# Joint score tile in two equal banks, first operands on two queues, and weight splits in halves

**Profile.** One profiled execution on the slowest core, in us unless ns is written; L12 is line 12 of the kernel. 1 busy time (PEld: TensorE's weight loads), 2 busy tenths in 40 slices (PEclk: granted clock), 3 DMA queues, 4 the chain that ended last, 5 costly groups with the idle time before them and its releaser, 6 DMA issues.

```text
span 1009.4 us, 17176 instructions
## 1 busy us (share of the span) xinstructions
PE 991.1 (98%) x6442; PEld 920.4 (91%) x6442; DVE 488.8 (48%) x1204; ACT 417.3 (41%) x1009; POOL 239.2 (24%) x326
## 2 busy tenths in 40 slices
PE   6999999999999999999999999999999999999998
PEld 3666799999999999999999999999999999999997
DVE  6778877667766776646567443112112112112211
ACT  4657666666655665543344542112112112112111
POOL 7655555444444444336000000000000000000000
PEclk9999999999999999999999999999999999999999
DMA  9333311111111220012013200100000000001001
GB/s 331 138 132 103 106 60 65 64 64 64 64 42 61 64 64 27 1 53 74 2 43 105 84 22 1 32 1 8 24 0 16 16 0 24 7 0 31 0 0 31
DMA packets 23817, 51.04 MB, mean 51 GB/s; under 512 B 2124, under 2 KB 11340, under 8 KB 23752
## 3 DMA queue, kind: packets, MB, share of 16 engines
q1 hardware_dynamic: 23752, 50.19, 15.0%
HBM read 45.30 MB, written 4.87 MB: 50 GB/s over the span
## 4 chain that ended last, share of the span: by engine, by line
PE 93%; DVE 3%; ACT 2%; issue 1%; DMA 0%; DVEq 0%; ACTq 0%
PE ps L615 30%; PE ps L548 20%; PE ps L625 15%; PE ps L563 9%; PE ps L527 4%; PE ps L487 4%; PE ps L473 4%; PE ps L513 4%; PE ps L465 2%; PE ps L503 2%; DVE pT L883 1%; DVE xs L920 1%; DVE probs L865 0%; DVE qb L845 0%; ACT probs L666 0%
## 5 line engine op out<-in xcount | busy, mean ns | idle before, releaser
L615 PE MATMUL ps<-xc,wtile 128*128 128x384 f32 x1728 | 311.1, 336 | 0.0
L615 PEld LDWEIGHTS ps<-xc,wtile 128*128 128x128 f32 x1728 | 301.6, 188 | 5.1
L548 PE MATMUL ps<-xs,wtile 128*128 128x256 f32 x1728 | 228.9, 285 | 2.2 <-DVE xs L920 1.4
L548 PEld LDWEIGHTS ps<-xs,wtile 128*128 128x128 f32 x1728 | 214.2, 190 | 4.2 <-issue 1.6
L1042 DVE TENSOR_TENSOR prod_c<-ps,prod_c 128x384 f32<-128x384 f32 x72 | 40.2, 558 | 293.3 <-PE ps L615 293.3
L625 PE MATMUL ps<-wod,uc 128*128 128x512 f32 x648 | 160.7, 393 | 0.0
L625 PEld LDWEIGHTS ps<-wod,uc 128*128 128x128 f32 x648 | 120.5, 188 | 23.6 <-DVE uc L1045 1.3
L393 POOL TENSOR_SCALAR probs<-probs,row_inv 128x128 f32<-128x128 f32 (+2 forms) x144 | 82.3, 584 | 205.6 <-DVE row_inv L875 205.5
L666 ACT ACTIVATE probs<-probs,row_min 128x128 f32<-128x128 f32 (+2 forms) x144 | 84.1, 585 | 86.5 <-DVE row_min L865 85.8
L563 PE MATMUL ps<-us,w 128*128 128x256 f32 x864 | 115.7, 283 | 1.2 <-DVE us L974 1.2
L563 PEld LDWEIGHTS ps<-us,w 128*128 128x128 f32 x864 | 107.7, 189 | 2.6 <-DVE us L974 1.6
(11 more groups left out here) (80 smaller groups left out, 1024.7 us busy)
## 6 DMA issues: line engine op xcount, KB each, us to landing
qk_raw<-qk SPq DMA_DIRECT2D x32, 608.0 KB, 3.8
w_raw<-w_gv SPq DMA_DIRECT2D x12, 512.0 KB, 3.3
v_raw<-v_l SPq DMA_DIRECT2D x16, 320.0 KB, 4.3
out<-act_T SPq DMA_DIRECT2D x18, 256.0 KB, 2.7
w3T<-w3t SPq DMA_DIRECT2D x8, 512.0 KB, 8.4
w_raw<-w SPq DMA_DIRECT2D x8, 512.0 KB, 4.5
wo_raw<-wo SPq DMA_DIRECT2D x12, 256.0 KB, 2.6
wout<-w_out SPq DMA_DIRECT2D x4, 512.0 KB, 6.2
```

The lines of the kernel that those rows point to most:

```text
L548: mm = pe.matmul(ps[:, up_bank(n), j * CB:(j + 1) * CB], up_w(t, a, j, kt), xs[:, c % 2, b, kt, :], start=(kt == 0 and x == 0), stop=(kt = ...
L615: mm = pe.matmul(ps[:, slot + j, 0:CC], up_w(t, a, j, kt), xc[:, b, kt, :], start=(kt == 0 and x == 0), stop=(kt == KT - 1 and x == 2))
```

**Starting point.**

- time, median of 3 runs: 1012.06 us (1011.4 to 1014.33)
- profiled execution: 1011.94 us, span 1009.4 us
- TensorE busy (matmul): 991.1 us, 98% of the span
- VectorE, ScalarE, GpSimd busy: 488.8, 417.3, 239.2 us
- chain that ended last: TensorE 93%, VectorE 3%, ScalarE 2%
- TensorE busy in the first 10 us: 1.92 us
- DMA share in the first 10 us: 0.80

**Computes.**

```python
scores = scale * q @ k.T + (cum[:, None] - cum[None, :])   # cum = cumsum(log f)
attn = softmax(where(causal, -1e9, scores)) @ v
x = attn as (2304, 512)
x = ((x @ w1) * (x @ w2)) @ w3 @ w_out                      # 512 -> 1024 -> 1024 -> 512
xn = x / sqrt(mean(x * x) + 1e-6) * rms_g
out = (silu(xn @ w_gate) * (xn @ w_val)) @ wo               # 512 -> 1536 -> 512
```

**Change tried.** It has three parts. The joint tile's 576 keys go to two banks of 288 columns and no longer to one of 512 and one of 64. At the start, the first head's rows and its decay rows are issued by ScalarE's queue, the first operand of `w3 @ w_out` is loaded as one quarter and the rest with the output weights in between, and two pieces, no longer one, stand ahead of the first slot. The splits of the first block's weights are made in halves, 16 in slots 11 to 20 and 24 to 29, where 8 whole ones stood in slots 13 to 29, and at another place in the slot: ahead of ScalarE's exponentials, and on VectorE ahead of the reciprocals that wait for them.

```diff
--- before.py
+++ after.py
@@ -59,8 +59,8 @@
     def w34_pieces(s):
 
         if s < 0:
-            return range(1)
-        return range(1 + s * 31 // B_SLOT, 1 + (s + 1) * 31 // B_SLOT) if s < B_SLOT else range(0)
+            return range(2)
+        return range(2 + s * 30 // B_SLOT, 2 + (s + 1) * 30 // B_SLOT) if s < B_SLOT else range(0)
 
     def w34_ends(s):
 
@@ -70,7 +70,7 @@
         return range((s - B_SLOT) * 12 // 5, (s - B_SLOT + 1) * 12 // 5) if B_SLOT <= s < SLOTS else range(0)
 
 
-    W12_SLOT = (13, 15, 17, 19, 21, 25, 27, 29)
+    W12_SLOT = (*range(11, 21), *range(24, 30))
 
     TAIL_PIECES = range((SLOTS - B_SLOT) * 12 // 5, 3 * STEPS)
 
@@ -194,6 +194,7 @@
         o_ps, o_copied, x_part, x_ready = sem("o_ps"), sem("o_copied"), sem("x_part"), sem("x_ready")
 
         wout_in = [sem(f"wout_in{i}") for i in range(4)]
+        w3_first = sem("w3_first")
         w3_in = [sem(f"w3_in{i}") for i in range(FT)]
         w34_ps, w34_hi, w34_lo = sem("w34_ps"), sem("w34_hi"), sem("w34_lo")
         w12_in = [sem(f"w12_in{i}") for i in range(FT)]
@@ -283,21 +284,22 @@
                 sp.dma_start(w_raw[t][:, :], w12[t]).then_inc(w12_in[t], 16)
 
             sp.dma_start(cum[:, 0, :], f).then_inc(f_in, 16)
-            load_qk(0)
-            load_w3(0)
+
+            first = w3T[0][:, :, :].rearrange("p f n -> p (f n)")
+            sp.dma_start(first[:, 0:2 * P], w3t[0, :, 0:2 * P]).then_inc(w3_first, 16)
             load_wout(0)
+            sp.dma_start(first[:, 2 * P:FT * P], w3t[0, :, 2 * P:FT * P]).then_inc(w3_in[0], 16)
+            load_wout(1)
             load_qk(1)
             load_v(0)
-            load_wout(1)
-
-            for h in range(2):
-
-                sp.wait_ge(padded, 3 * h + 1)
-                for part in range(2):
-                    sp.wait_ge(parted, part + 1)
-                    sp.dma_start(kb[64 + part:65 + part, h, :].bitcast(F32),
-                                 cum_parts[h:h + 1, part, :].bitcast(F32)).then_inc(cum_in[h], 16)
-                load_wout(2 + h)
+            load_wout(2)
+
+            sp.wait_ge(padded, 4)
+            for part in range(2):
+                sp.wait_ge(parted, part + 1)
+                sp.dma_start(kb[64 + part:65 + part, 1, :].bitcast(F32),
+                             cum_parts[1:2, part, :].bitcast(F32)).then_inc(cum_in[1], 16)
+            load_wout(3)
             load_w3(1)
             sp.dma_start(cum_dram.rearrange("h a s -> h (a s)"),
                          cum_parts[:, :, :].rearrange("h a s -> h (a s)").bitcast(F32)).then_inc(cum_saved, 16)
@@ -459,7 +461,7 @@
                 if s >= 1:
                     pe.wait_ge(biased, units_to(s - 1))
                 if grp == 2:
-                    for bank, k0, k1 in ((SC, 0, BANK), (SC + 1, BANK, S)):
+                    for bank, k0, k1 in ((SC, 0, S // 2), (SC + 1, S // 2, S)):
                         for side in range(2):
                             for x, (qx, kx) in enumerate(((qa, ka), (qb, kb))):
                                 mm = pe.matmul(ps[:, bank, 0:k1 - k0], qx[:, side, BANK:QW], kx[:, side, k0:k1],
@@ -518,9 +520,11 @@
             def w34_piece(w):
                 n, quarter = divmod(w, 4)
                 if quarter == 0:
-                    pe.wait_ge(w3_in[n], 16)
+                    pe.wait_ge(w3_first if n == 0 else w3_in[n], 16)
                     if n >= 2:
                         pe.wait_ge(w34_lo, n - 1)
+                if n == 0 and quarter == 1:
+                    pe.wait_ge(w3_in[0], 16)
                 for fb in range(2 * quarter, 2 * quarter + 2):
                     if n == 0 and fb % 2 == 0:
                         pe.wait_ge(wout_in[fb // 2], 16)
@@ -540,7 +544,7 @@
                     elif n >= 1:
                         pe.wait_ge(sB.mul, n - 1 if n > TAIL_STEP else n)
                     if c == 0:
-                        pe.wait_ge(w12_lo, t + 1)
+                        pe.wait_ge(w12_lo, 2 * t + 2)
                 for kt in range(KT):
                     if t == 0 and j == 0:
                         pe.wait_ge(sB.xs_lo, KT * c + kt + 1)
@@ -695,9 +699,10 @@
                 for n in w34_ends(s - 1):
                     w34_hi_part(n)
 
-            def w12_hi_part(t):
+            def w12_hi_part(i):
+                t, half = i // 2, slice(i % 2 * KT * P, (i % 2 + 1) * KT * P)
                 act.wait_ge(w12_in[t], 16)
-                act.activation(wtile[:, t, HI, :], w_raw[t][:, :], ACT.Copy).then_inc(w12_hi, 1)
+                act.activation(wtile[:, t, HI, half], w_raw[t][:, half], ACT.Copy).then_inc(w12_hi, 1)
 
             def xs_hi(c):
                 act.wait_ge(x_ready, evacs_to(batches_for(c)))
@@ -765,16 +770,25 @@
                     if n in GATE_STEP:
                         gate_hi_part(GATE_STEP[n])
 
+            act.dma_start(qk_raw[:, 0, :], qk[0]).then_inc(qk_in[0], 16)
 
             act.wait_ge(warm, 1)
             act.activation(row_inv[:, 0:1], row_sum[:, 0:1], ACT.Ln).then_inc(warm, 1)
             act.wait_ge(clipped, 2)
             act.activation(cum[:, 2, :], cum[:, 1, :], ACT.Ln).then_inc(logged, 1)
             head_q(0)
+
+            act.wait_ge(padded, 1)
+            for part in range(2):
+                act.wait_ge(parted, part + 1)
+                act.dma_start(kb[64 + part:65 + part, 0, :].bitcast(F32),
+                              cum_parts[0:1, part, :].bitcast(F32)).then_inc(cum_in[0], 16)
             for s in range(SLOTS):
                 p, grp = divmod(s, 5)
                 if s >= 3:
                     copy_o(s - 3)
+                if s in W12_SLOT:
+                    w12_hi_part(W12_SLOT.index(s))
                 if s < GROUPS:
                     exp(s)
                 early, late = halves(b_pieces(s))
@@ -792,8 +806,6 @@
                     head_q(2 * p + 1)
                 if grp == 3 and p + 1 < PAIRS:
                     head_q(2 * p + 2)
-                if s in W12_SLOT:
-                    w12_hi_part(W12_SLOT.index(s))
                 if s == B_SLOT - 1:
                     xs_hi(0)
             copy_o(GROUPS - 1)
@@ -856,8 +868,8 @@
                     elif i == 0:
                         dve.wait_ge(consts, 4 if s == 1 else 1)
                     if t == 4:
-                        src, mask = ps[:, SC:SC + 2, :].rearrange("p b n -> p (b n)")[:, 0:S], masks[:, 0:S]
-                        dst = probs[:, s % 2, 0:S]
+                        src = ps[:, SC:SC + 2, 0:S // 2]
+                        mask, dst = (x.rearrange("p (b n) -> p b n", b=2) for x in (masks[:, 0:S], probs[:, s % 2, 0:S]))
                     else:
                         mask = masks[:, TRIANGLE - 192 * t:TRIANGLE + 192].rearrange("p (b n) -> p b n", n=192)[:, :, 0:P]
                         src, dst = (x.rearrange("p (b n) -> p b n", n=P) for x in
@@ -909,9 +921,10 @@
                 for n in w34_ends(s - 1):
                     w34_lo_part(n)
 
-            def w12_lo_part(t):
-                dve.wait_ge(w12_hi, t + 1)
-                dve.tensor_tensor(wtile[:, t, LO, :], w_raw[t][:, :], wtile[:, t, HI, :].bitcast(F32),
+            def w12_lo_part(i):
+                t, half = i // 2, slice(i % 2 * KT * P, (i % 2 + 1) * KT * P)
+                dve.wait_ge(w12_hi, i + 1)
+                dve.tensor_tensor(wtile[:, t, LO, half], w_raw[t][:, half], wtile[:, t, HI, half].bitcast(F32),
                                   ALU.subtract).then_inc(w12_lo, 1)
 
             def xs_lo(c):
@@ -1009,6 +1022,8 @@
                     bias_and_min(s)
                 if s >= 3:
                     add_o(s - 3)
+                if s in W12_SLOT:
+                    w12_lo_part(W12_SLOT.index(s))
                 early, late = halves(b_pieces(s))
                 for m in early:
                     b_piece(m)
@@ -1026,8 +1041,6 @@
                     head_q_lo(2 * p + 1)
                 if grp == 3 and p + 1 < PAIRS:
                     head_q_lo(2 * p + 2)
-                if s in W12_SLOT:
-                    w12_lo_part(W12_SLOT.index(s))
                 if s == B_SLOT - 1:
                     xs_lo(0)
             add_o(GROUPS - 1)

```

**Predicted.** TensorE was taken to bound most of the changed part, VectorE only the last ten slots before the first block. Terms of 1.7, 4.0 and 2.0 us, 7.7 off 1012.1, gave 1004.4 us, 8 times in 10 between 1000.0 and 1009.0.

**After the run.** The kernel now needs 1.3% less time.

The changed kernel takes 999.21 us (median of four, 999.15 to 999.32), beside 1012.16 us: a ratio of 0.9869, 95% interval 0.9852 to 0.9886. The profiled execution takes 999.32 us.

The account below looks back on a forecast made before the run.

Parts of the forecast that it names:

- the start: Before the first slot: one warm piece of 1.72 us moves into idle time, decay rows no longer land last; 1.7 us.
- the joint tile: On TensorE, in a stretch without slack: eight products of 288 columns save 0.25 us in each of 16 tiles; 4.0 us.
- the splits: Before two joint tiles and the first block: half splits remove waiting and some of the slow start; 2.0 us.
- about half: Before two joint tiles and the first block: the share of TensorE's 3.5 us of waiting that half splits should remove.
- 0.25 us for a tile: In each of 16 joint tiles: gain taken from eight products going from 1.34 us to about 1.06 us.

**Why the direction was right and the size too small.**

The forecast was a sum of three terms: 1.7 us for the start, 4.0 us for the joint tile, 2.0 us for the splits, 7.7 us in all. The kernel gained 12.95 us (1012.16 to 999.21); the two profiled executions differ by 12.62 us, 12.0 of it between the first and the last instruction. **The main cause is the place of the weight splits in the slot, together with the joint tile's two equal banks.** With the place alone moved the kernel took 1005.49 us, with the banks alone 1005.86 us, beside 1012.17.

- **Splits: forecast 2.0 us, found about 6.2 us.** This is the term that failed. The step was that VectorE holds TensorE up only in the ten slots before the first block, and that a better place removes "about half" of the 3.5 us of waits there, before two joint tiles and the first block, and some of the slow products behind them. The change removed nearly all of these waits: 2.07 us before the joint tiles, and 1.2 of 1.39 us before the first block. (With the place alone moved, 0.6 us before one joint tile stayed.) Two further sums had been left out or made small. Between the joint tiles of slots 27 and 32 another 1.28 us went (28.87 us became 27.26, less 0.33 for the tile), and with the place alone moved that stretch took 27.58 us: the splits had held VectorE up there, too, while the first block already ran. And TensorE's granted clock, 0.80 and 0.77 from 116 to 124 us before, was 1.00 after. Reckoned from the clock, 0.20 and 0.23 of 4 us each are 1.7 us; the same products of that stretch took 6.29 us before and 4.73 at full clock, with the banks alone changed, which is 1.56 us. Each of the three parts alone gave this back, so it isn't the splits' alone. The 6.2 us are an estimate, the sum of these four.
- **Why the place matters.** VectorE's instructions start in the order of its list. Before, the split stood last in the slot: VectorE idled 0.55 us for the exponentials, then 0.52 us for ScalarE's part of the split, and made the next bias pass, for which the scores behind it wait, later by the split's 1.35 us. Moved up between the bias pass and the reciprocals, the split runs where VectorE idled, and ScalarE's part is ready early. Slot 19 took VectorE 4.84 us from bias pass to bias pass before and 3.34 us with the place alone moved. Halving alone, at the old place, kept a wait of 1.6 us and gave 3.0 us, of which the clock, at full speed there too, is about half. Halves at the new place took 1004.70 us, whole splits there 1005.49, with overlapping intervals, and by the joint tile of slot 27 TensorE stood level in the two (132.81 and 132.76 us). So beyond the place, halving won nothing on TensorE. Some 0.5 us elsewhere goes with halving: the time beyond the first and the last instruction is 1.85 to 1.96 us in all 18 runs of the four kernels with halves, and 2.26 to 2.58 us in all 40 of the four with whole splits. What lies behind that isn't shown.
- **Joint tile: forecast 4.0 us, found 5.3 us.** Where TensorE waits for nothing, joint tiles stood 27.60 us apart before and 27.27 after, so each of the 16 gave 0.33 us. The mechanism was right and the size was off: the term's 0.25 us for a tile counted the tile alone. The tile itself gave 0.23 us (1.34 to 1.11). The rest came from behind it. Before, the last narrow products of 64 columns and the product behind them:

```profile
250.91 0.27 PE L465 MATMUL ps<-kb,qb 128*128 128x64 f32 x1
251.02 0.28 PE L465 MATMUL ps<-ka,qa 128*128 128x64 f32 x1
251.13 0.28 PE L465 MATMUL ps<-kb,qb 128*128 128x64 f32 x1
251.24 2.03 PE L548 MATMUL ps<-xs,wtile 128*128 128x256 f32 x15
```

  Starts are 0.11 us apart for 64 columns; and after the change 0.13 us apart for 288:

```profile
241.19 0.30 PE L467 MATMUL ps<-ka,qa 128*128 128x288 f32 x1
241.33 0.29 PE L467 MATMUL ps<-kb,qb 128*128 128x288 f32 x1
241.46 1.23 PE L552 MATMUL ps<-xs,wtile 128*128 128x256 f32 x9
```

  Four and a half times the columns cost some 0.02 us more. The Trainium skill ("TensorE: Matmul & The Clock Gate", section "Back-to-back issue gap") says that the distance of products is set by the weight load and the product together; the trace agrees in that a narrow product does not come cheaper than 0.11 us, and products of 128 columns stand 0.11 us apart, too. The piece of the weights' product behind the tile, four products, took 1.80 us in the chain before and 1.72 after, so what followed the narrow products came later, too.
- **Start: forecast 1.7 us, found about 0.35 us.** The step that failed is that the decay rows would no longer land last once they had ScalarE's queue. They landed 4.78 us after they were made, before 3.82, and the sums themselves were made 0.64 us later, as the decay's input landed 3.5 us after its issue and no longer 2.0. The scores began at 13.73 us, not 12.1. So the piece of 1.72 us that left the slots was paid for by 1.59 us of later start. With the old start and all else of the change the kernel took 999.68 us, beside 999.21, and the second block began at 542.29 us, beside 541.94. The second queue didn't make the loads faster: in the first 10 us they moved 273 GB/s, before 295. The Trainium skill ("DMA: Bandwidth & Descriptors", section "Issuing engines are not separate DMA queues") says that transfers of all issuing engines run on the same 16 DMA engines and interleave; these two rates fit that. Why the rows were late stays open. The engines were no busier than before (from 8 to 14 us 0.90 of their time, before 0.98), but one load more, 512 KB of the output weights, had been issued ahead of the rows (3656 KB, before 3144): at the 342 GB/s measured there some 1.5 us, an estimate, which would be enough. No run changed the queue and kept the order of the loads.
- **Parts alone do not add up.** Banks, splits and start gave 6.3, 7.5 and 2.4 us when each was changed alone, 16.2 in all, and 12.95 together. Each alone left the granted clock at 1.00 from 116 to 124 us. So each alone counts the clock's 1.6 us, and together it counts once: 16.2 less twice 1.6 is 13.0. That it comes so near to 12.95 is in part luck, as smaller sums of a few tenths of a us are left out, such as waits which two parts each shorten.

**What to carry to other kernels.**

Before placing filler work on an engine, read its list between two passes that others wait for: filler belongs in the idle time between a pass and what must come back from another engine, not ahead of the next pass. Split columns evenly rather than filling one bank and leaving a narrow remainder, and count what the narrow products delay behind them, here 0.1 of 0.33 us a tile. When parts are measured one at a time, look for a shared cost, here the clock, that each of them removes, or the sum will be too large.

**What was not expected of the hardware.**

TensorE's clock fell in the kernel before in one place, behind a wait of 1.39 us ahead of the first block, to 0.80 and 0.77 in two stretches of 4 us. In stretches of 1 us it was 1.00 up to 118 us, then 0.69, 0.50, 0.50 and 0.60, and 1.00 again from 122 us: the lower of its levels of 2.4 and 1.2 GHz, while TensorE was busy again. With the two banks alone the waits there were no shorter in all (1.7 us for xs, and 2.0 us before joint tiles, where the kernel before had 1.4 and 2.1), and the clock stayed at 1.00 in the trace. So the length of the waits alone doesn't decide it; what does was not settled. It isn't the kernel alone, either: of the four executions with the banks alone one had a mean granted clock of 0.998, as 12 of the 13 executions of the kernel before beside it had, and the others 0.999 or 1.000. The Trainium skill ("TensorE: Matmul & The Clock Gate", section "What's actually happening") says that the chip watches activity in windows which run freely, without regard to when a kernel starts; shifts by a microsecond could then decide, and no run here shows more than that it fits.

The second of two transfers of 2.2 KB landed 4.78 us after its data were made on ScalarE's queue, where only the first head's rows had gone ahead of it, and 3.82 us behind the bulk loads of the one queue.

The time beyond the first and the last instruction, 2.3 to 2.6 us with whole splits, was 1.9 us in every run with halves; the cause isn't shown.
